# Attention on TensorE: the low part of the probabilities multiplied with all 128 columns of the split values

## Chip, cores and metric

One core of a Trainium2 chip runs the whole program. The metric is the device time of one execution in microseconds; lower is better.

## Reference

The reference is an attention within clusters, then a mixture of experts, then a gated product. The change lies in the attention, in its last line, the product of the probabilities and the values. There are 16 pairs of batch and head, with 768 rows and 64 values in each row.

```python
def _attn_ref(q, k, v, centroids):                      # q, k, v: (2, 8, 768, 64)
    ...
    mask = q_assign[:, :, :, None] == k_assign[:, :, None, :]
    scores = scale * np.matmul(q, k.transpose(0, 1, 3, 2))
    scores = np.where(mask, scores, -1000000000.0)
    scores = scores - np.max(scores, axis=-1, keepdims=True)
    attn = np.exp(scores)
    attn = attn / (np.sum(attn, axis=-1, keepdims=True) + 1e-09)
    return np.matmul(attn, v).astype(np.float32)

def reference(**kwargs):
    attn_out = _attn_ref(**attn_kwargs)
    ...
    x = _moe_ref(x=x, **moe_kwargs)                     # one of 8 experts for each of 1536 rows
    return _moe2_ref(x=x, **moe2_kwargs)                # (x @ w_a * (x @ w_b)) @ w_out
```

## The kernel before

The program goes through three stages: attention, the experts, and the gated product. For precision, operands are split into a high and a low part of type float32r, and a product is the sum of the products of the parts. In attention, 128 rows of scores are made at a time; ACT makes the exponentials (`probs`), TensorE transposes them in two portions of three blocks, ACT copies the transposed block as `pT_hi`, and DVE writes what is left as `pT_lo`. For each head, half of the rows (384) and key tile, `probs_v` adds two products into one bank: `pT_hi` with both parts of v (a stationary block of 128 columns, high and low side by side), and `pT_lo` with the high part alone (64 columns). The bank then holds 128 partitions, and `turn_back_tile` transposes them back and adds the upper and lower 64 with one matmul, whose right side is `back_w`. TensorE's program fixes the order: scores, transposes, the small similarity products for the next pair of heads, and these products are interleaved.

Of the kernel before, what the change touches and what calls it, by code (L numbers as in the profile page):

```python
# [22 lines left out]
def attention_moe_gate(nc, qT, kT, v, cen, w_gate, w1, w2, w_a, w_b, w_out, out):  # L23
    G, D, S = qT.shape
# [31 lines left out]
    with ExitStack() as ctx:  # L56
        def sb(name, shape, dt, scope=ctx):
            return scope.enter_context(nc.sbuf_tensor(name, shape, dt))
# [99 lines left out]
        v_split = sb("v_split", [P, 2, QT, 2, D], F32R, att)  # L158
# [23 lines left out]
        pT_lo = sb("pT_lo", [P, 2, QT, HALF], F32R, att)  # L182
# [43 lines left out]
        oT_ps = bank[:, 6, 0:HALF]  # L226
        x_ps = bank[:, 6, 0:GT * XW].rearrange("p (j w) -> p j w", w=XW)
        last_pT_ps = [bank[:, 0, 0:HALF], bank[:, 1, 0:HALF]]
        last_oT_ps = bank[:, 2, 0:HALF]
# [232 lines left out]
        def static(j):  # L462
            return isinstance(j, int)
# [1242 lines left out]
        def _(pe):  # L1706
# [16 lines left out]
            def similarity(pp, t):  # L1723
                if t == 0:
                    if static(pp) and pp == 1:
                        pe.wait_ge(s_cTs, 6)
                    pe.wait_ge(s_pair, 32 * (pp + 1))
                    pe.wait_ge(s_hotr, pp)
                done = sim_rows(pp, t, sims[:, t * 2 * C:(t + 1) * 2 * C])
                if t == 2 * QT - 1:  # L1730
                    done.then_inc(s_sims, 1)
# [51 lines left out]
            def transpose_probs(n, slot, pT_ps=pT_ps, pp=None, first_sim=(None, None), back=None, values=None):  # L1783
                pe.wait_ge(s_exp, n + 1)
                for part, done in ((0, s_TA), (1, s_TB)):
                    if values is not None and part == 1:
                        probs_v(*values, (0,))
                    if not static(n) or 1 <= n < G * QT - 1:
                        pe.wait_ge(s_pl, 2 * n - 1 + part)
                    for j in range(QT // 2):  # L1790
                        kt = part * (QT // 2) + j
                        if back is not None and kt > GT:
                            turn_back_tile(*back, kt - GT - 1)
                        if first_sim[part] is not None:
                            similarity(pp, first_sim[part] + j)
                        last = pe.transpose(pT_ps[part][:, j * P:(j + 1) * P], probs[:, slot, kt * P:(kt + 1) * P], ident[:, :])  # L1796
                    last.then_inc(done, 1)
                if back is not None:
                    turn_back_tile(*back, GT - 1)

            def probs_v(g, slot, half, key_tiles, oT_ps=oT_ps, pp=None, first_sim=None):
                if key_tiles[0] == 0:
                    pe.wait_ge(s_pl, 2 * (g * QT + (half + 1) * GT) - 1)
                    pe.wait_ge(s_vs, g + 1)
                    if not static(g) or g >= 1 or half == 1:
                        pe.wait_ge(s_x, 2 * g + half)
                for kt in key_tiles:
                    hi_lo = v_split[:, slot, kt].rearrange("p two d -> p (two d)")
                    if kt == 0:
                        pe.matmul(oT_ps, hi_lo, pT_hi[:, half, kt], start=True, stop=False)  # L1810
                    if first_sim is not None:
                        similarity(pp, first_sim + kt - key_tiles[0])
                    pe.matmul(oT_ps[0:D], v_split[:, slot, kt, 0], pT_lo[:, half, kt], start=False, stop=False)  # L1813
                    if kt > 0:
                        last = pe.matmul(oT_ps, hi_lo, pT_hi[:, half, kt], start=False, stop=(kt == QT - 1))  # L1815
                if key_tiles[-1] == QT - 1:
                    last.then_inc(s_pv, 1)

            def last_probs_v(g, slot):
                pe.wait_ge(s_exp, G * QT)  # L1820
                pe.wait_ge(s_ph, 2 * G * QT)
                for kt in range(QT - 1):
                    pe.matmul(last_oT_ps, v_split[:, slot, kt].rearrange("p two d -> p (two d)"), pT_hi[:, 1, kt],
                              start=(kt == 0), stop=False)
                pe.wait_ge(s_pl, 2 * G * QT)
                for kt in range(QT):
                    pe.matmul(last_oT_ps[0:D], v_split[:, slot, kt, 0], pT_lo[:, 1, kt], start=False, stop=False)
                pe.matmul(last_oT_ps, v_split[:, slot, QT - 1].rearrange("p two d -> p (two d)"), pT_hi[:, 1, QT - 1],
                          start=False, stop=True).then_inc(s_pv, 1)

# [15 lines left out]
            def head(pp, slot):  # L1846
# [6 lines left out]
                for qt in range(QT):  # L1853
                    n = g * QT + qt
                    score(pp, g, n, slot, qt)
                    apart = before and slot == 0
                    if before or qt >= 2:
                        values = None
                        if apart and qt % GT == 2:
                            values = (g, slot, 0) if qt == QT - 1 else (g - 1, 1 - slot, 1)  # L1860
                        transpose_probs(n - 2, qt % 2, pp=pp + 1, first_sim=sims_by_transposes.get(qt, (None, None)),
                                        back=(g - 1, qt // GT) if apart and qt % GT == 1 else None, values=values)
                    if first and (slot, qt) == (0, 1):
                        spin(2)
                    if first and slot == 0 and 1 <= qt <= 4:
                        for t in range(3):
                            similarity(pp + 1, 3 * (qt - 1) + t)
                    if first and (slot, qt) == (0, 1):
                        spin(2)
                    if before and not apart and qt % GT == 1:  # L1870
                        turn_back(g - 1, qt // GT)
                    if before and qt == 2:
                        probs_v(g - 1, 1 - slot, 1, range(1 if apart else 0, GT))
                    if before and qt % GT == 0:
                        probs_v(g - 1, 1 - slot, qt // GT, range(GT, QT), pp=pp + 1, first_sim=3 if sim and not first and qt == 0 else None)
                    if qt == QT - 1:
                        probs_v(g, slot, 0, range(1 if apart else 0, GT))
                    if more and slot == 1 and qt == (3 if first else 1):
                        hot_transposes(pp + 1)
                    if static(pp) and pp == PAIRS - 1 and slot == 1 and qt == 3:  # L1880
                        first_ranks()
# [63 lines left out]
            transpose_probs(N - 1, 1, last_pT_ps)  # L1945
            turn_back(G - 1, 0)
            last_probs_v(G - 1, 1)
            for j in range(GT):
                pe.wait_ge(s_oT, 2 * G + j // 2)
# [291 lines left out]
```

## Time and profile before

| what | before |
|---|---|
| time, median of 3 runs | 781.24 us (781.2 to 781.25) |
| time of the profiled execution | 781.25 us |
| its span | 779.5 us |
| TensorE matmul (PE) busy | 770.6 us, 99% |
| TensorE weight load (PEld) busy | 687.6 us, 88% |
| VectorE (DVE) busy | 575.9 us, 74% |
| ScalarE (ACT) busy | 404.0 us, 52% |
| share of PE in the chain that ended last | 92% |
| granted TensorE clock, share of full speed | 0.999 |
| PE busy from 25 us to 249 us (attention loop) | 223.70 us of 224.00 us |
| longest sum of waits of a PE line for DVE or ACT | 0.5 us |

A busy time is the sum of the stretches in which an engine works; matmuls are pipelined, so one lasts longer than its distance to the next, and the distance between two starts is what a matmul costs. The chain that ended last follows the program back from its last instruction, at each step to what released it.

### The profile page before, as it was taken

To read this page: it belongs to the slowest core of one execution; us is meant where nothing else is said; L and a number is where in the kernel's file an instruction comes from. 1 tells how busy PE (TensorE), PEld (TensorE's weight loads), DVE (VectorE), ACT (ScalarE), POOL (GpSimd) and SP (SyncE) were. 2 spreads that over 40 slices of the span, in tenths; PEclk is the share of its full clock that TensorE was granted. 3 is DMA by queue.
4 is the path that set the end of the run, shared out by engine and by line. 5 is a ranking of instruction groups with operands and counts; after the bars stand their busy time and mean duration, and the time that the engine had idled before them with its cause. 6 is when DMAs were issued, how large, how long until landed. Compare 5 with 4: busy or idle time off the path is not lost.

```text
span 779.5 us, 14047 instructions
## 1 busy us (share of the span) xinstructions
PE 770.6 (99%) x4539; PEld 687.6 (88%) x4540; DVE 575.9 (74%) x944; ACT 404.0 (52%) x803; POOL 541.0 (69%) x451
## 2 busy tenths in 40 slices
PE   8999999999999999999999999999999999999997
PEld 5899999999998688888888888899999999999996
DVE  5988988988998898999873707256666766665575
ACT  7878877878887434334343443253334443332330
POOL 6898988988984244364463646598778989768742
PEclk9999999999999999999999999999999999999999
DMA  7473363364233386777774221223222224221202
GB/s 205 121 199 99 106 183 108 101 173 123 61 98 118 102 261 203 233 251 252 220 244 149 82 68 41 68 82 109 69 77 72 68 73 158 68 69 57 78 1 81
DMA packets 50495, 96.12 MB, mean 123 GB/s; under 512 B 18144, under 2 KB 20192, under 8 KB 50448
## 3 DMA queue, kind: packets, MB, share of 16 engines
q1 hardware_dynamic: 43712, 78.80, 33.6%
q0 software_dynamic: 3856, 11.33, 4.7%
q10 hardware_dynamic: 2880, 5.39, 1.9%
q8 instruction: 26, 0.43, 0.2%
q14 instruction: 21, 0.17, 0.1%
HBM read 82.72 MB, written 11.30 MB: 121 GB/s over the span
## 4 chain that ended last, share of the span: by engine, by line
PE 92%; issue 3%; DVE 2%; POOL 1%; DMA 1%; ACT 1%; POOLq 1%; DVEq 0%; ACTq 0%
PE bank L1985 10%; PE bank L1984 10%; PE bank L1983 10%; PE bank L2056 9%; PE bank L2016 9%; PE bank L1796 8%; PE bank L2060 4%; PE bank L2023 4%; PE bank L1759 4%; PE bank L1780 4%; PE bank L1813 4%; PE bank L1815 3%; PE bank L1837 2%; PE bank L2030 2%; PE bank L1721 2%
## 5 line engine op out<-in xcount | busy, mean ns | idle before, releaser
L966 ACT ACTIVATE pT_hi<-bank 128x384 fp32r<-128x384 f32 x192 | 87.7, 491 | 36.1 <-PE bank L1796 33.3
L1259 DVE TENSOR_TENSOR pT_lo<-bank,pT_hi 128x384 fp32r<-128x384 f32 x192 | 99.4, 548 | 9.4 <-ACT pT_hi L966 9.1
L1291 DVE TENSOR_REDUCE neg_max<-bank 128x1 f32<-128x768 f32 x96 | 91.2, 951 | 17.5 <-PE bank L1780 16.9
L799 POOL TENSOR_TENSOR xT_lo<-xT_raw,xT_hi 128x512 fp32r<-128x512 f32 x18 | 27.5, 1527 | 100.2 <-ACT xT_raw L1029 100.2
L1796 PE MATMUL bank<-ident,probs 128*128 128x128 f32 x576 | 94.1, 276 | 0.3 <-DVE pT_lo L1259 0.3
L986 ACT ACTIVATE probs<-bank,neg_max 128x768 f32<-128x768 f32 x96 | 86.8, 904 | 6.1 <-DVE neg_max L1291 5.3
L1796 PEld LDWEIGHTS bank<-ident,probs 128*128 128x128 f32 x576 | 74.8, 151 | 6.3 <-issue 0.8
L488 DVE TENSOR_TENSOR w_split<-stage,w_split 128x1024 fp32r<-128x1024 f32 x56 | 78.8, 1412 | 1.8
L2056 PE MATMUL bank<-w_split,hT_hi 128*128 (+1 forms) x304 | 77.2, 396 | 0.0
L2016 PE MATMUL bank<-w_split,xT_hi 128*128 (+1 forms) x304 | 75.4, 390 | 0.2
L2016 PEld LDWEIGHTS bank<-w_split,xT_hi 128*128 128x128 f32 x304 | 57.0, 188 | 12.6 <-issue 0.8
L1580 DVE SCALAR_TENSOR_TENSOR out_acc<-bank,gate,out_acc 128x512 f32<-128x512 f32 x59 | 43.8, 750 | 32.4 <-PE bank L1985 32.4
L2056 PEld LDWEIGHTS bank<-w_split,hT_hi 128*128 128x128 f32 x304 | 55.6, 188 | 10.9
L1813 PE MATMUL bank<-pT_lo,v_split 128*64 128x384 f32 x186 | 63.5, 356 | 0.0
L805 POOL TENSOR_TENSOR hT_lo<-hT_raw,hT_hi 128x512 fp32r<-128x512 f32 x38 | 54.9, 1452 | 12.4 <-ACT hT_raw L1039 11.9
L484 DVE CAST w_split<-stage 128x1024 fp32r<-128x1024 f32 x52 | 55.4, 1065 | 9.6 <-PE bank L2060 9.4
L1033 ACT ACTIVATE h_relu<-bank 128x512 f32<-128x512 f32 x38 | 22.8, 599 | 63.6 <-PE bank L2023 63.6
L1759 PE MATMUL bank<-k_hl,q_hh 128*128 128x512 f32 x192 | 52.2, 354 | 0.3 <-ACT probs L986 0.3
L1815 PE MATMUL bank<-pT_hi,v_split 128*128 128x384 f32 x155 | 52.1, 336 | 0.0
L1983 PE MATMUL bank<-wo_ops,ab_ops 128*128 128x512 f32 x132 | 51.8, 393 | 0.0
L1985 PE MATMUL bank<-wo_ops,ab_ops 128*128 128x512 f32 x132 | 51.6, 391 | 0.0
L1984 PE MATMUL bank<-wo_ops,ab_ops 128*128 128x512 f32 x132 | 51.5, 390 | 0.0
(340 smaller groups left out, 2134.6 us busy)
## 6 DMA issues: line engine op xcount, KB each, us to landing
stage<-w SPq DMA_DIRECT2D x64, 512.0 KB, 4.7
k_raw<-kT SPq DMA_DIRECT2D x32, 192.0 KB, 3.4
q_raw<-qT SPq DMA_DIRECT2D x32, 192.0 KB, 3.6
stage<-w_a SPq DMA_DIRECT2D x12, 512.0 KB, 3.3
stage<-w_b SPq DMA_DIRECT2D x12, 512.0 KB, 3.2
stage<-w_out SPq DMA_DIRECT2D x12, 512.0 KB, 3.5
sorted_y<-y_sb ACTq DMA_DIRECT2D x19, 257.0 KB, 3.5
q_pair<-qT SPq DMA_DIRECT2D x8, 384.0 KB, 4.5
```

The lines of the kernel that those rows point to most:

```text
L966: act.activation(pT_hi[:, half, part * GT:(part + 1) * GT, j * P:(j + 1) * P], pT_ps[part].rearrange("p (k q) -> p k q", q=P), ACT.Copy).t ...
L986: act.activation(probs[:, qt % 2], scores[qt % 2][:, 0:S], ACT.Exp, bias=neg_max[:, qt % 2:qt % 2 + 1], accum_out=row_sum[:, slot, qt, 0:1 ...
L1259: dve.tensor_tensor(pT_lo[dst], pT_ps[part].rearrange("p (k q) -> p k q", q=P), pT_hi[dst].bitcast(F32), ALU.subtract).then_inc(s_pl, 1)
L1291: dve.tensor_reduce(neg_max[:, qt % 2:qt % 2 + 1], scores[qt % 2][:, 0:S], AX_X, ALU.max, negate=True).then_inc(s_max, 1)
L1759: pe.matmul(scores[qt % 2][:, lo:hi], q_hh[:, slot, at], k_hl[:, slot, lo:hi], start=True, stop=False)
L1796: last = pe.transpose(pT_ps[part][:, j * P:(j + 1) * P], probs[:, slot, kt * P:(kt + 1) * P], ident[:, :])
L1813: pe.matmul(oT_ps[0:D], v_split[:, slot, kt, 0], pT_lo[:, half, kt], start=False, stop=False)
L1983: pe.matmul(ps, lh, rh, start=first, stop=False, skip_group_check=onto)
L1984: pe.matmul(ps, lh, rl, start=False, stop=False, skip_group_check=onto)
L1985: return pe.matmul(ps, ll, rh, start=False, stop=last, skip_group_check=onto)
L2016: pe.matmul(h_ps[half], xT_hi[:, par, cols(c)], ring((r % 2) * HELD + c, part)[:, cols(half, 512)], start=(c == 0 and part == 0), stop=False)
L2056: pe.matmul(y_ps, hT_hi[:, cols(k)], ring((r % 2) * HELD + C1 + k // 2, part)[:, cols(k % 2, 512)], start=(k == 0 and part == 0), stop=False)
```

## The change

In `probs_v` and in `last_probs_v` the product of `pT_lo` now takes both parts of v, all 128 columns of the block, and writes all 128 partitions of the bank in place of the first 64. The product of the two low parts is thereby added to the sum.

```diff
@@ probs_v
                     if first_sim is not None:
                         similarity(pp, first_sim + kt - key_tiles[0])
-                    pe.matmul(oT_ps[0:D], v_split[:, slot, kt, 0], pT_lo[:, half, kt], start=False, stop=False)
+                    pe.matmul(oT_ps, hi_lo, pT_lo[:, half, kt], start=False, stop=False)
                     if kt > 0:
                         last = pe.matmul(oT_ps, hi_lo, pT_hi[:, half, kt], start=False, stop=(kt == QT - 1))
@@ last_probs_v
                 for kt in range(QT):
-                    pe.matmul(last_oT_ps[0:D], v_split[:, slot, kt, 0], pT_lo[:, 1, kt], start=False, stop=False)
+                    pe.matmul(last_oT_ps, v_split[:, slot, kt].rearrange("p two d -> p (two d)"), pT_lo[:, 1, kt],
+                              start=False, stop=False)
```

## Rows read from the trace of the kernel before

**Rows 1.** Timeline of PE in attention: start us, duration us, engine, line, operation, tiles, columns.

```profile
203.98 0.42 PE L1810 MATMUL bank<-pT_hi,v_split 128*128 128x384 f32 x1
204.24 0.34 PE L1813 MATMUL bank<-pT_lo,v_split 128*64 128x384 f32 x1
...
204.66 0.42 PE L1813 MATMUL bank<-pT_lo,v_split 128*64 128x384 f32 x1
204.92 0.33 PE L1815 MATMUL bank<-pT_hi,v_split 128*128 128x384 f32 x1
205.09 0.33 PE L1813 MATMUL bank<-pT_lo,v_split 128*64 128x384 f32 x1
205.26 0.34 PE L1815 MATMUL bank<-pT_hi,v_split 128*128 128x384 f32 x1
```

**Rows 2.** Timeline of PE, a low product behind a similarity product.

```profile
192.41 0.37 PE L1813 MATMUL bank<-pT_lo,v_split 128*64 128x384 f32 x1
192.62 0.33 PE L1815 MATMUL bank<-pT_hi,v_split 128*128 128x384 f32 x1
```

## The prediction

> TensorE bounds the kernel where the change acts: it is busy 99% of the span, and in the attention stage it hardly waits for another engine. So what counts is the distance from the start of one matmul to the start of the next, and how much of a weight load shows in it.
>
> The change touches the 186 products of p's low part in the attention loop and 6 at its end. Each keeps its 384 moving columns; only its stationary block grows from 64 to 128 columns. No instruction is added or removed, and what ACT reads from the bank has the same size.
>
> Within a run of these products the pitch is set by the moving columns. A high product, whose block already has 128 columns, starts 0.17 us after the low one before it (205.09 to 205.26), and the low one starts 0.17 us after a high one [rows 1]. The wider load is thus hidden, and for most of the 192 the sum is zero. Behind the transposes the load is in the open, but there too the width doesn't show: the high product with 128 columns takes 0.26 us until the next start (203.98 to 204.24), the low one with 64 takes 0.26 us as well (204.66 to 204.92) [rows 1].
>
> One place is left. Behind a similarity product the low product takes 0.21 us until the next start [rows 2]. If the full block costs 0.26 us there, as behind a transpose, each pays 0.05 us; by the code 18 products stand so (three in each of six pairs), which makes 0.9 us. Nothing is removed that could pay back. The likeliest sum is 781.24 + 0.7 = 781.9 us.
>
> The strongest way to end clearly slower: the narrow load also helps behind the transposes, in some 30 places, and at 0.05 us each the time would be about 783.6 us. A gain would need the change between block widths to cost something today, and the pitch of 0.17 us on both sides speaks against it.
>
> I expect 781.9 us, 8 times in 10 between 781.1 and 783.2; faster by over 0.2% 3%, within 0.2% 80%, slower by over 0.2% 17%.

## The result and the profile after

The changed kernel takes 782.68 us (median of 16 runs, 782.45 to 784.41); the kernel before, run between, 781.25 us (16 runs, 781.14 to 781.99). The ratio is 1.002 with a 95% interval of 1.0013 to 1.0027: slower by 1.43 us, small but clear of the noise.

The page of the kernel after: span, busy us of each engine with its share of the span and its instructions, and each engine's share of the chain that ended last:

```profile
span 780.8 us, 14047 instructions
PE 772.1 (99%) x4539; PEld 694.3 (89%) x4540; DVE 576.1 (74%) x944; ACT 404.0 (52%) x803; POOL 541.1 (69%) x451
...
PE 92%; issue 3%; DVE 1%; POOL 1%; DMA 1%; ACT 1%; POOLq 1%; ACTq 0%
```

The same numbers of instructions, the same 99% of PE, the same 92% of PE in the chain. The profiled execution took 782.53 us. What grew is PE, by 1.5 us, and PEld, by 6.7 us. The second number is no price: most of the longer loads still run under a matmul. The Trainium skill (Perfetto Trace Analysis, Identifying the Most-Contended Engine) judges how close TensorE is to its limit by MFU (the share of the peak arithmetic that a kernel reaches) and the busy share of weight loads, and not by the busy share of matmuls. Here the busy share of weight loads rose, but 6.7 us more of it went with 1.4 us more time, so the measured distances have to give the size.

The changed line, as its instructions are listed (duration ns min/median/max, first and last start us), in the kernel before:

```profile
L1813 PEld LDWEIGHTS bank<-pT_lo,v_split x186: 133/136/172, 24.7 to 248.8; 128*64 128x64 f32 x186
L1813 PE MATMUL bank<-pT_lo,v_split x186: 331/339/420, 24.9 to 248.9; 128*64 128x384 f32 x186
```

and after:

```profile
L1813 PEld LDWEIGHTS bank<-pT_lo,v_split x186: 187/188/225, 24.7 to 250.0; 128*128 128x128 f32 x186
L1813 PE MATMUL bank<-pT_lo,v_split x186: 333/339/423, 24.8 to 250.2; 128*128 128x384 f32 x186
```

The median load grew by 52 ns, the median matmul by nothing. The last of these products starts 1.3 us later (248.9 to 250.2 us), so the loss arises within the attention loop.

Where in the loop? The timeline of PE after (start, duration, engine, line, operation, tiles, form), behind similarity products and within a run, answering [rows 2] and [rows 1]:

```profile
193.28 0.30 PE L1721 MATMUL bank<-cen_pair,q_pair 128*128 x2
193.42 0.42 PE L1813 MATMUL bank<-pT_lo,v_split 128*128 128x384 f32 x1
193.68 0.33 PE L1815 MATMUL bank<-pT_hi,v_split 128*128 128x384 f32 x1
193.85 0.30 PE L1721 MATMUL bank<-cen_pair,k_pair 128*128 x2
...
201.11 0.42 PE L1813 MATMUL bank<-pT_lo,v_split 128*128 128x384 f32 x1
201.37 0.33 PE L1815 MATMUL bank<-pT_hi,v_split 128*128 128x384 f32 x1
201.54 0.34 PE L1813 MATMUL bank<-pT_lo,v_split 128*128 128x384 f32 x1
201.72 0.34 PE L1815 MATMUL bank<-pT_hi,v_split 128*128 128x384 f32 x1
201.89 0.35 PE L1813 MATMUL bank<-pT_lo,v_split 128*128 128x384 f32 x1
202.08 0.34 PE L1815 MATMUL bank<-pT_hi,v_split 128*128 128x384 f32 x1
```

Behind a similarity product the low product now takes 0.26 us until the next start (193.42 to 193.68), where it took 0.21 [rows 2]. Within a run most distances stay at 0.17 to 0.18 us, but one here is 0.19 (201.89 to 202.08). Behind a transpose the distance is 0.26 us as before [rows 1]:

```profile
205.82 0.42 PE L1813 MATMUL bank<-pT_lo,v_split 128*128 128x384 f32 x1
206.08 0.34 PE L1815 MATMUL bank<-pT_hi,v_split 128*128 128x384 f32 x1
```

Summed over both traces, from the start of the first high product to that of the last (24.66 to 252.88 us before, 24.58 to 254.14 us after), the loop with the last products behind it grew from 228.22 to 229.56 us, by 1.34 us. Mean distances from a low product's start to the next one's, worked out from the starts in both traces:

| low product | count | before ns | after ns | sum us |
|---|---|---|---|---|
| behind a similarity product, before a high one | 18 | 204.6 | 257.2 | +0.95 |
| between two high products | 81 | 173.7 | 178.1 | +0.36 |
| behind a transpose, before a high one | 39 | 256.1 | 258.7 | +0.10 |

No other neighbourhood moved by 0.1 us, and the small ones nearly cancel (1.41 against 1.34).

The weight loads of the same stretch show why. Timeline of PEld before:

```profile
192.39 0.14 PEld L1813 LDWEIGHTS bank<-pT_lo,v_split 128*64 128x64 f32 x1
192.44 0.19 PEld L1815 LDWEIGHTS bank<-pT_hi,v_split 128*128 128x128 f32 x1
```

and after:

```profile
193.39 0.19 PEld L1813 LDWEIGHTS bank<-pT_lo,v_split 128*128 128x128 f32 x1
193.50 0.19 PEld L1815 LDWEIGHTS bank<-pT_hi,v_split 128*128 128x128 f32 x1
```

The next load starts 0.05 to 0.06 us behind the start of the narrow one and 0.11 us behind the wide one, and the next matmul is later by as much.

### The profile page after: what moved, and what is told of

Same layout as the page of the kernel before. It is cut to its first block, busy times and chain, and to the rows that moved or that the text cites. A ratio compares the mean times of both kernels' runs of the same rounds, so it can differ in the third digit from the quotient of the medians.

```text
span 780.8 us, 14047 instructions
## 1 busy us (share of the span) xinstructions
PE 772.1 (99%) x4539; PEld 694.3 (89%) x4540; DVE 576.1 (74%) x944; ACT 404.0 (52%) x803; POOL 541.1 (69%) x451
## 4 chain that ended last, share of the span: by engine, by line
PE 92%; issue 3%; DVE 1%; POOL 1%; DMA 1%; ACT 1%; POOLq 1%; ACTq 0%
PE bank L1986 10%; PE bank L1985 10%; PE bank L1984 10%; PE bank L2057 9%; PE bank L2017 9%; PE bank L1796 8%; PE bank L2061 4%; PE bank L2024 4%; PE bank L1759 4%; PE bank L1813 4%; PE bank L1780 4%; PE bank L1815 3%; PE bank L1838 2%; PE bank L2031 2%; PE bank L1721 2%
## 5 line engine op out<-in xcount | busy, mean ns | idle before, releaser
L1813 PE MATMUL bank<-pT_lo,v_split 128*128 128x384 f32 x186 | 64.8, 363 | 0.0
```

What stands on the lines that cost most here:

```text
L1813: pe.matmul(oT_ps, hi_lo, pT_lo[:, half, kt], start=False, stop=False)
```

## The experiments

Theories: (A) most of the cost is the longer weight load in the one place where nothing covers it, behind the similarity products. (B) All wider products cost a little each. (C) It isn't the load but the low product's own full block (the wider write, the same block twice in a row).

| kernel | median us | less before, same chip | loop us | loop growth us |
|---|---|---|---|---|
| full block, but 64 columns behind similarity products | 782.11 | +0.37 | 228.59 | +0.37 |
| full block behind similarity products alone | 782.83 | +1.09 | 229.19 | +0.97 |
| all blocks as before, similarity products moved | 782.80 | +1.06 | 229.34 | +1.12 |
| 96 columns behind similarity products alone | 782.30 | +0.56 | 228.72 | +0.50 |

On the chip of these four the kernel before had a median of 781.74 us and was less steady (781.14 to 791.79 in 35 runs, 12 of each kernel). Each interval of a ratio holds 1 there, so the times alone settle nothing; the distances in the traces carry the verdicts. Behind a similarity product they repeat within 1 ns: 203.7 to 204.7 ns in the four traces with 64 columns there and the next product a high one, 257.2 ns in both with 128. Loop growth is against the trace before, taken earlier, from one trace of each kernel. It is less sure than the distances: the first kernel here and the one with another tile's block below load blocks of the same widths, and grew by 0.37 and 0.52 us.

**Full block everywhere but behind the similarity products** (label e1).

```diff
-                    pe.matmul(oT_ps, hi_lo, pT_lo[:, half, kt], start=False, stop=False)
+                    wide = P if first_sim is None else D
+                    pe.matmul(oT_ps[0:wide], hi_lo[:, 0:wide], pT_lo[:, half, kt], start=False, stop=False)
```

> The full block everywhere, except in the 18 low products that stand right behind a similarity product: these keep 64 columns as before. Theory: most of the cost is the wider weight load, which nothing hides behind a similarity product; there the distance from the low product to the next start grew from 204.6 to 257.2 ns, 18 times, 0.95 us. So this kernel is at about 781.7 us, near 0.95 us under the changed kernel, and only the small growth within runs of products and behind transposes (0.4 us in the trace) is left. Rival: all 192 wider products cost alike, about 7 ns each (1.43 us / 192); then 18 of them are worth 0.13 us and the kernel is at about 782.5 us.

Measured 782.11 us, ratio 1.001 (0.9988 to 1.0033). The timeline of PE, and the line's two forms (count, busy us, mean ns, idle before):

```profile
193.26 0.30 PE L1721 MATMUL bank<-cen_pair,q_pair 128*128 x2
193.40 0.37 PE L1814 MATMUL bank<-pT_lo,v_split 128*64 128x384 f32 x1
193.60 0.33 PE L1816 MATMUL bank<-pT_hi,v_split 128*128 128x384 f32 x1
```

```profile
L1814 PE MATMUL bank<-pT_lo,v_split 128*128 128x384 f32 x168 | 57.2, 357 | 0.0
L1814 PE MATMUL bank<-pT_lo,v_split 128*64 128x384 f32 x18 | 6.6, 366 | 0.0
```

The distance is back at 0.20 us and the loop is 0.97 us shorter than with the full block everywhere, though 168 of 186 products in it stay wide. (B), by which the 18 were worth 0.13 us, falls.

**Full block behind the similarity products alone** (label e2): `wide = D if first_sim is None else P`, in the kernel before.

> The kernel before, with the full block of 128 columns only in the 18 low products right behind a similarity product. Theory: 781.25 + 0.95 = 782.2 us, and 257 ns from such a product to the next start. Rival (all wider products cost alike): 781.25 + 0.13 = 781.4 us.

Measured 782.83 us, ratio 1.0007 (0.9999 to 1.0016). Timeline of PE:

```profile
193.36 0.30 PE L1721 MATMUL bank<-cen_pair,q_pair 128*128 x2
193.50 0.42 PE L1814 MATMUL bank<-pT_lo,v_split 128*128 128x384 f32 x1
193.75 0.33 PE L1816 MATMUL bank<-pT_hi,v_split 128*128 128x384 f32 x1
```

On average 257.2 ns; 18 wide products alone lengthen the loop by 0.97 us. With the run above, the two halves make the whole, as far as such sums can be trusted: 0.37 and 0.97 are 1.34 us.

**Similarity products moved in front of the high product** (label e3).

```diff
-                    if first_sim is not None:
-                        similarity(pp, first_sim + kt - key_tiles[0])
                     pe.matmul(oT_ps[0:D], v_split[:, slot, kt, 0], pT_lo[:, half, kt], start=False, stop=False)
+                    if first_sim is not None:
+                        similarity(pp, first_sim + kt - key_tiles[0])
                     if kt > 0:
```

> The kernel before, with every low product at 64 columns, but the 18 similarity products moved by one place: from in front of the low product to in front of the high product of the same key tile, whose block has 128 columns in any case. Theory: what counts is the width of the block that is loaded behind a similarity product, whichever product it is; the high products there take 257 ns until the next start where they took 174, the low ones fall from 205 to 174, and the time is 782.2 us, though no block grew. Rival: the cost lies in the low product's own full block (the wider write to the bank, or the same block loaded twice in a row); then the time stays at 781.25 us.

Measured 782.80 us, ratio 0.9993 (0.9966 to 1.0021). Timeline of PE:

```profile
194.28 0.33 PE L1811 MATMUL bank<-pT_lo,v_split 128*64 128x384 f32 x1
194.45 0.30 PE L1721 MATMUL bank<-cen_pair,q_pair 128*128 x2
194.59 0.42 PE L1815 MATMUL bank<-pT_hi,v_split 128*128 128x384 f32 x1
194.85 0.34 PE L1811 MATMUL bank<-pT_lo,v_split 128*64 128x384 f32 x1
```

No block grew, and the high product now takes 0.26 us, while the low one, no longer behind a similarity product, takes 0.17. That holds for 12 of the 18 low products; the other six now stand behind a transpose and take 0.26 us, so sums over several neighbours have to be compared. The similarity products come in six groups of three; from the last transpose in front of a group to the score behind it, the mean is 1694 ns before, 1850 with the full block everywhere and 1859 here, which is 52 and 55 ns more a place. The loop grew by 1.12 us. So it is the place that makes the width cost, and (C) isn't needed for the main part.

**96 columns behind the similarity products alone** (label e4): `wide = D if first_sim is None else 96`, in the kernel before.

> The kernel before, with 96 columns in the 18 low products right behind a similarity product. Theory: the load in the open grows with the columns, so 32 columns more are half of 52.6 ns: 231 ns until the next start, and 781.25 + 0.47 = 781.7 us. Rival: the cost is a step that any block over 64 columns pays in full: 257 ns and 782.2 us.

Measured 782.30 us, ratio 1.0003 (0.9994 to 1.0012). Timeline of PE:

```profile
192.89 0.30 PE L1721 MATMUL bank<-cen_pair,q_pair 128*128 x2
193.02 0.39 PE L1814 MATMUL bank<-pT_lo,v_split 128*96 128x384 f32 x1
193.25 0.33 PE L1816 MATMUL bank<-pT_hi,v_split 128*128 128x384 f32 x1
```

The mean is 231.1 ns (18 products, 230 to 235), in the middle between 204.6 and 257.2: no step at the first columns over 64, but a price that grows with the columns.

**The small rest.** Two more kernels, with one run each, asked why a low product between two high ones rose from 173.7 to 177.6 ns in the first experiment. The kernel before took 781.57 us beside them. In the first, the loop's low products take another tile's block, so that the sum they add is of other values (label e5):

```diff
+                    wide = P if first_sim is None else D
+                    block = v_split[:, slot, (kt + 3) % QT].rearrange("p two d -> p (two d)")
+                    pe.matmul(oT_ps[0:wide], block[:, 0:wide], pT_lo[:, half, kt], start=False, stop=False)
```

> As the run with the full block everywhere but behind the similarity products, except that each low product in the loop takes the block of the key tile three places on, so that no two products in a row load the same block (the sum that it adds is that of other values, with the same sizes). It asks after the small rest, 0.3 to 0.4 us: a low product between two high ones took 173.7 ns on average before and 177.6 there, because 24 of 81 took 182 ns or more, where none did before. Theory: in a run of full blocks a load has hardly any time to spare (189 ns for a load against 174 ns from start to start), so a small delay shows; then the mean stays at about 177.6 ns with another block too. Rival: it is the same block loaded twice in a row; then the mean falls back to about 173.7 ns and the attention loop shortens by some 0.3 us.

Measured 782.07 us; the mean is 178.1 ns, and the long distances are still there (25 of 81 at 182 ns or more). Timeline of PE:

```profile
199.01 0.35 PE L1815 MATMUL bank<-pT_lo,v_split 128*128 128x384 f32 x1
199.19 0.34 PE L1817 MATMUL bank<-pT_hi,v_split 128*128 128x384 f32 x1
```

The same block twice in a row is not the reason. In the second, the loop's other low products take 96 columns (label e6): `wide = 96 if first_sim is None else D`, with the tile's own block.

> As the run with the full block everywhere but behind the similarity products, with 96 columns in place of 128 in the loop's other low products. Theory (a full load has no time to spare): 32 columns less leave some 26 ns, so the long distances of 182 ns and more are gone and the mean of a low product between two high ones is near 174 ns. Rival (the same block loaded twice in a row, or any block over 64 columns): the mean stays near 177.6 ns.

Measured 782.06 us; of the 81 distances none of 182 ns or more is left (the longest is 180 ns), but the mean is 175.4 ns, not 174. Timeline of PE:

```profile
201.14 0.34 PE L1815 MATMUL bank<-pT_lo,v_split 128*96 128x384 f32 x1
201.32 0.33 PE L1817 MATMUL bank<-pT_hi,v_split 128*128 128x384 f32 x1
201.49 0.33 PE L1815 MATMUL bank<-pT_lo,v_split 128*96 128x384 f32 x1
...
208.49 0.35 PE L1817 MATMUL bank<-pT_hi,v_split 128*128 128x384 f32 x1
208.67 0.52 PE L1759 MATMUL bank<-k_hl,q_hh 128*128 128x512 f32 x2
```

But the long distances aren't gone from the loop. Behind the high product that stands last in a run, in front of the scores, 17 of 58 now took 182 ns or more (one is the last pair of rows), where it was 8 with the full block everywhere and none before. The loop still grew by 0.26 us, which such sums can't tell from 0.37. So at 96 columns long distances are found in another place, and what delays a product now and then was not found.

## Why the prediction was right, and where its sizes were off

The prediction was 781.9 us, within 781.1 to 783.2; the measured time is 782.68 us. So the range and the place of the main cost were right, but the growth was 1.43 us where 0.7 us was forecast.

**The main cause.** The stationary block of the low product (that of `pT_lo`) grew from 64 to 128 columns, and so did its weight load. Behind a similarity product, which streams only 32 columns, the longer load isn't covered, and the next product is later by as much: the distance from such a low product to the next start rose from 204.6 to 257.2 ns, 18 times, 0.95 us of the 1.34 us by which the attention loop grew. With the full block in these 18 places alone the loop grew by 0.97 us, with it everywhere else by 0.37 us. With the similarity products moved in front of the high products (those of `pT_hi`), which always had 128 columns, the loop grew by 1.12 us though no block had changed, and the stretches around the moved products by 55 ns a place. The load's own records agree: the next load started 58, 85 and 111 ns after a load of 64, 96 and 128 columns there (means of 18; the 96 in a kernel of their own). By the Trainium skill (TensorE: Matmul & The Clock Gate, LDWEIGHTS (loading the stationary operand)) a load takes the number of columns divided by 1.2 in ns, which makes an estimate of 53 ns for 64 more; the trace agrees with 52.6 ns.

**"TensorE bounds the loop, so distances between starts count": right.** The low product's matmuls kept their median duration of 339 ns, VectorE, ScalarE and GpSimd were busy for the same time within 0.2 us, and the growth of the loop is found again in the distances.

**"18 low products behind a similarity product pay 0.05 us each, 0.9 us": right,** 52.6 ns and 0.95 us. The size came by an analogy that doesn't hold, though. The prediction took 0.26 us as the price of a full load in the open, because a product behind a transpose takes 0.26 us, and said that the load is in the open there too. It isn't: widening it changed that distance by only 2.6 ns (256.1 to 258.7). The records read otherwise: a low product's start is recorded 28 ns after the last transpose's start, where transposes follow each other at 109 ns (medians), and 28 + 256 is 284, nearly the same as 109 + 174, a transpose and a product within a run. So that 0.26 us seems to hold the rest of the transpose. (This is worked out from the recorded starts; no run tested it by itself.) That two unlike sums both came to 0.26 us was luck. The same reading disposes of the way to 783.6 us that the prediction feared, 0.05 us more in some 30 places behind transposes: 39 such places gave 0.10 us together.

**"Within a run of these products the wider load is hidden, the sum is zero": the mis-sized term.** It was read from single distances of 0.17 us. The mean between two high products rose by 4.4 ns, and 81 of them make 0.36 us, a quarter of the loss. Most distances hardly moved, but 27 of 81 went to 182 ns or more, where none had been above 179. With another tile's block in the low products the mean stayed at 178.1 ns, so the same block twice in a row is not the reason. With 96 columns the long ones were gone there and the mean was 175.4 ns, but behind the last high product of a run 17 of 58 distances were then 182 ns or more, where none had been. That wide loads leave too little time to absorb an occasional delay would fit this, but it isn't shown, and what makes the delay stays open.

**The sum.** The prediction worked out 0.9 us and then added 0.7 us, and no row gives a reason for the cut. The three measured terms (0.95, 0.36 and 0.10 us) added to 781.25 make 782.66 us, beside 782.68 measured. That they come so close is in part luck: the attention loop as a whole grew by 1.34 us, and the other 0.09 us of the 1.43 was not traced.

## What to carry to other kernels

The width of a stationary block costs according to what streams before it: here 64 columns more cost 4.4 ns behind a product that streams 384 columns, 2.6 ns behind a transpose of 128 and 52.6 ns behind a product that streams 32. Put narrow blocks behind short matmuls and wide ones behind long matmuls, and price a change of width by its neighbourhoods, each with its count, from the distance between starts. Where two rows show the same distance, look how each is made up before one prices the other, and take means over all places, since 4 ns in each of 81 places don't show in rows that are rounded to 10 ns.

## What the runs showed of the hardware that was not expected

- Behind a product that streams 32 columns, the price rose evenly with the columns of the load: 204.6, 231.1 and 257.2 ns to the next start with 64, 96 and 128 columns, 0.82 ns for each column more.
- In a run of matmuls that each load 128 columns and stream 384, about a third of the distances from a low product to the high one behind it (24 to 27 of 81 in three traces) were 182 to 186 ns in place of some 174, also where two products in a row loaded different blocks. With 64 columns in every second load none of 81 was over 179 ns in the kernel before, and one was 182 in another trace. The cause was not found.
